# Order of TensorE's and VectorE's work in a Fourier transform stage: inverse rows first, spectral products between the steps of the unfolding

## What was changed

TensorE issues `irows` ahead of `cols` in each turn of the loop. Inside `irows` the odd half (x = 1) comes first and has a semaphore of its own, `irows_odd`, on which ScalarE's copy of the odd half waits; the even half increments `irows_mm`. VectorE begins a turn with `unfold`, which waits for both; the first `times` then stands between `unfold` and `turn_sign`, the second between `turn_sign` and `add_halves`.

```diff
+    irows_odd = sem("irows_odd")
@@ TensorE
-            for x in range(2):
+            for x, done in ((1, irows_odd), (0, irows_mm)):
                 z = Z[t % 2][0:2 * H1, :, x * H2:(x + 1) * H2, :].rearrange("p a i c -> p a (i c)")
-                mm = nc.tensor.matmul(ps[3][0:N1, x, 0:W4], idft_rows[0:2 * H1, x * N1:(x + 1) * N1], z,
-                                      start=True, stop=True)
-            mm.then_inc(irows_mm, 1)
+                nc.tensor.matmul(ps[3][0:N1, x, 0:W4], idft_rows[0:2 * H1, x * N1:(x + 1) * N1], z,
+                                 start=True, stop=True).then_inc(done, 1)
@@
         for g in range(NG + 2):
             t = g - NU
+            if 0 <= t - 2 < NT:
+                irows(t - 2)
             if g < NG:
                 cols(g)
-            if 0 <= t - 2 < NT:
-                irows(t - 2)
             if 0 <= t - 1 < NT:
                 icols(t - 1)
@@ ScalarE
         def after_irows(t):
-            act.wait_ge(irows_mm, t + 1)
+            act.wait_ge(irows_odd, t + 1)
@@ VectorE
         def unfold(t):
             dve.wait_ge(odd_ready, t + 1)
+            dve.wait_ge(irows_mm, t + 1)
@@
         for t in range(NT + 2):
+            if t >= 2:
+                unfold(t - 2)
             if t < NT:
                 times(t, 0)
+            if t >= 2:
+                turn_sign(t - 2)
+            if t < NT:
                 times(t, 1)
             if t >= 2:
-                unfold(t - 2)
-                turn_sign(t - 2)
                 add_halves(t - 2)
             if t < NT:
                 spectrum(t)
```

## The computation

```python
def _attn_ref(x, v, pos_emb, w1, w2):            # B, S, D = 2, 11456, 128
    h_filt = (np.maximum(pos_emb @ w1, 0.0) @ w2) * window
    u = x * v
    L = 2 * S
    Uf = np.fft.rfft(u, n=L, axis=1)
    Hf = np.fft.rfft(h_filt, n=L, axis=0)
    y = np.fft.irfft(Uf * Hf[None, :, :], n=L, axis=1)[:, :S, :]
    return (x * y).astype(np.float32)
```

## The kernel as it stood

| What | Value |
|---|---|
| Time, median of 3 runs | 1880.43 us (1877.85 to 1880.54) |
| The profiled execution: its time | 1881.35 us |
| The profiled execution: its span | 1879.5 us |
| Whole span, busy: TensorE, VectorE, ScalarE, GpSimd | 97%, 77%, 62%, 49% |
| Stretch 400 to 450 us, busy: TensorE, VectorE, ScalarE, GpSimd | 49.71, 49.45, 25.85, 25.37 us of 50 |
| Granted clock of TensorE in that stretch | 1.00 |
| One `after_irows` copy on ScalarE (L500) | 0.54 us |

### Its profile

How to read it: one execution, slowest core, us unless ns; L and a number is a source line. 1 busy time by engine, 2 the same in 40 slices (tenths; PEclk the granted TensorE clock), 3 DMA queues, 4 the chain that set the end, 5 groups by cost and what they waited for, 6 DMA issues and landing times.

```text
span 1879.5 us, 36559 instructions
## 1 busy us (share of the span) xinstructions
PE 1816.0 (97%) x10048; PEld 1444.6 (77%) x10048; DVE 1456.1 (77%) x3289; ACT 1173.3 (62%) x2461; POOL 918.7 (49%) x889
## 2 busy tenths in 40 slices
PE   8999999999988779999999999997999999999998
PEld 5776767767758768888888888876788888888886
DVE  5567999999997677777777777776677777777776
ACT  2885555554534447777777777775566666666665
POOL 2446555555551037777777777774333333333333
PEclk9999999999989979999999999998999999999999
DMA  2003455556865621111111111225211121121221
GB/s 94 1 9 89 109 120 126 123 121 145 183 125 112 132 74 42 47 48 48 46 47 49 47 46 48 49 61 108 63 45 45 45 65 45 45 87 45 84 64 59
DMA packets 233467, 138.26 MB, mean 74 GB/s; under 512 B 142184, under 2 KB 221170, under 8 KB 233250
## 3 DMA queue, kind: packets, MB, share of 16 engines
q1 hardware_dynamic: 211490, 97.46, 22.4%
q0 software_dynamic: 21888, 39.70, 7.6%
HBM read 96.13 MB, written 43.09 MB: 74 GB/s over the span
## 4 chain that ended last, share of the span: by engine, by line
PE 68%; DVE 21%; issue 5%; DMA 2%; POOL 1%; ACT 1%; SPq 1%; POOLq 0%; ACTq 0%; DVEq 0%
PE ps L1581 18%; PE ps L1585 17%; PE ps L1582 17%; DVE POOLED L597 6%; DVE ps L606 3%; PE ps L413 3%; PE ps L426 3%; PE ps L1755 2%; DVE POOLED L642 2%; DVE POOLED L613 2%; DVE POOLED L632 2%; DVE POOLED L630 2%; PE ps L1207 1%; PE ps L2289 1%; PE ps L2267 1%
## 5 line engine op out<-in xcount | busy, mean ns | idle before, releaser
L2503 POOL DMA_INDIRECT out<-moe_o,moe_idx x192 | 187.6, 977 | 383.5 <-DVE moe_o L2428 330.9
L2418 DVE SCALAR_TENSOR_TENSOR moe_h_lo<-ps,moe_h_hi 128x512 fp32r<-128x512 f32 x384 | 259.9, 688 | 120.3 <-ACT moe_h_hi L2352 113.2
L1581 PE MATMUL ps<-moe_x_hi,moe_w_hi 128*128 128x512 f32 x760 | 306.6, 403 | 4.4 <-DVE moe_w_lo L2391 2.2
L1581 PE MATMUL ps<-moe_h_hi,moe_w_hi 128*128 128x512 f32 x760 | 305.2, 402 | 0.0
L1585 PE MATMUL ps<-moe_h_lo,moe_w_hi 128*128 128x512 f32 x760 | 298.0, 392 | 0.7 <-DVE moe_h_lo L1959 0.4
L1585 PE MATMUL ps<-moe_x_lo,moe_w_hi 128*128 128x512 f32 x760 | 298.0, 392 | 0.0
L2352 ACT ACTIVATE moe_h_hi<-ps 128x512 fp32r<-128x512 f32 x384 | 230.0, 599 | 108.4 <-PE ps L1585 100.0
L1582 PE MATMUL ps<-moe_x_hi,moe_w_lo 128*128 128x512 f32 x760 | 296.9, 391 | 0.0
L1582 PE MATMUL ps<-moe_h_hi,moe_w_lo 128*128 128x512 f32 x760 | 296.6, 390 | 0.0
L1959 DVE SCALAR_TENSOR_TENSOR moe_h_lo<-ps,moe_h_hi 128x512 fp32r<-128x512 f32 x376 | 256.8, 689 | 35.1 <-ACT moe_h_hi L1843 28.9
L1843 ACT ACTIVATE moe_h_hi<-ps 128x512 fp32r<-128x512 f32 x376 | 225.7, 604 | 83.0 <-PE ps L1585 68.1
(11 more groups left out here) (257 smaller groups left out, 3206.2 us busy)
## 6 DMA issues: line engine op xcount, KB each, us to landing
moe_x<-rows SPq DMA_DIRECT2D x49, 260.0 KB
X<-in_x SPq DMA_DIRECT2D x64, 192.5 KB, 5.1
V<-in_v SPq DMA_DIRECT2D x64, 192.5 KB, 4.2
XF<-in_xf SPq DMA_DIRECT2D x64, 192.5 KB, 2.6
moe_w_raw<-in_moe_w SPq DMA_DIRECT2D x24, 512.0 KB, 4.3
SPEC<-attention SPq DMA_DIRECT2D x23, 512.0 KB, 7.6
attention<-POOLED SPq DMA_DIRECT2D x48, 220.0 KB
rows<-moe_out,moe_r_idx POOLq DMA_INDIRECT x196
```

The source lines that it names most:

```text
L1581: nc.tensor.matmul(o, hi, m_hi, start=start, stop=False)
L2418: nc.vector.scalar_tensor_tensor(out=h_lo[c][:], in0=ph[c % 4][:], scalar=0.0, in1=h_hi[c][:].bitcast(F32), op0=ALU.max, op1=ALU.subtract) ...
L2503: pool.indirect_dma_start(dst, bass.IndirectOffsetOnAxis(ap=idx[:, a:a + 1].bitcast(U32), axis=0), o[:, a, :], None, bounds_check=last_row ...
```

## On the chip

Run time went up by 0.51%.

| | Median us | Runs, range |
|---|---|---|
| Before | 1880.46 | 5, 1877.85 to 1882.54 |
| With the change | 1890.32 | 5, 1889.18 to 1893.73 |

The change makes the kernel slower by half a per cent: the ratio is 1.0051, with a 95% interval of 1.004 to 1.0062. The profiled execution has a span of 1887.4 us, against 1879.5.

A forecast was written before the change was run, and what follows sets the result against it. The prediction took a loop of waits through ScalarE to bound the data loop: 4.22 + 3.51 + 0.76 + 4.55 = 13.04 us over two turns, 6.52 against 6.37. Over 64 turns that adds about 10 us: 1890 us, range 1874 to 1898.

The forecast's parts named there:

- VectorE's gain: VectorE in the data loop: products filling the gaps before the sign and the sum save about 0.24 us a turn, to 6.13.
- The loop through ScalarE: Data loop, forward rows through ScalarE's copies, unfolding, sum and inverse rows to the next rows: 13.04 us over two turns, 6.52 each.
- The second loop: Data loop, inverse rows, forward columns, both products and the sum of the halves: asks for 6.42 us or so.
- The early signal of the odd half: ScalarE's copy of the odd inverse rows: its early signal gains nothing, as ScalarE, not TensorE, comes last before that copy.
- The number of turns: Data loop: 64 turns at 0.15 us each give about 10 us more; the other stages stay as they are.

## Looking back

### Why the prediction was right

**The cause.** The change made the kernel 9.9 us slower (1880.46 to 1890.32) because it closes a loop of waits through ScalarE that asks for more time than a turn took before. A turn here is the time from one sum of the halves (the last step of the unfolding on VectorE) to the next. TensorE now does the inverse rows of unit t-2 right behind the forward rows of the next unit. ScalarE must take its copies after the forward rows first, then the odd half of the inverse rows, and only then can VectorE unfold. From there the loop goes over both products to the sum, whose end frees the PSUM tile for the next inverse rows, and TensorE's fixed order leads to the next forward rows. The trace after adds up to 4.30 + 3.50 + 0.76 + 4.51 = 13.07 us for two turns, 6.53 a turn, against 6.37 before, in 58 regular turns (in the five behind them, 37.6 us in both kernels, the next stage has begun); they alternate between 6.40 and 6.66. With nothing changed but ScalarE's order, the odd half copied ahead of the copies after the forward rows, the changed kernel took 1882.6 us beside 1880.71 of the kernel before, and its turn was 6.40: of the 9.9 us 1.9 are left. That shows the cause of about 8 of the 9.9 us.

**VectorE's gain: right, and not used.** I had read from the kernel before that the sign and the sum each wait for the instruction ahead of them to drain, 0.12 us each, so that filling both gaps would take its turn from 6.37 to 6.13. In the trace after, the distances are the short ones, but a wait for ScalarE stands ahead of each unfolding, 0.20 and 0.46 us in turn. The same two gaps filled with other work, the orders of the other engines left alone (first product, unfold, second product, sign, half of the spectrum, sum), gave turns of 6.12 us and 1864.86 us against 1881.76. The saving is there; the new order of TensorE, together with ScalarE's old one, took it and more.

**The loop through ScalarE: right, 13.04 us forecast, 13.06 measured.** I had added it up from the forward rows to the unfolding 4.22, to the sum 3.51, to the inverse rows 0.76 and to the next forward rows 4.55. Two terms were off by little, in opposite directions: the copy of the odd half doesn't overlap with the copy before it (4.30 instead of 4.22), and from the inverse rows to the next forward rows it is 4.51. That the total came within 0.02 us is in part luck.

**The second loop: right.** I had put inverse rows, forward columns, both products and the sum at 6.42 us. With ScalarE's order changed the turn was 6.40, and the first product waited 0.18 us for the columns, as that loop asks. With VectorE's old order and TensorE's new one, all of the unfolding stands in that loop, and the turn was 7.71 us (1962.63 us in a single run).

**The early signal of the odd half: wrong.** I had written that it gains nothing, since ScalarE comes last before that copy anyway. With the copy waiting for both halves again, all else as in the change, the kernel took 1897.15 us, 6 to 7 us more than the change. The step failed in more than one way. In the regular turns of the change the copy starts 1.57 and 1.84 us after the inverse rows in turn, and both halves take 1.73: in every second turn ScalarE would have come before TensorE. I hadn't asked what the next shorter loop becomes when a signal comes later: inverse rows (both halves, 1.73), copy (0.58), unfolding to sum (3.50), signal (0.75), 6.56 us in a single turn, just above the 6.53 of the loop over two. That is worth 1.7 us. And I had looked at the regular turns only: in the five irregular ones at the end the kernel without the early signal took 41.1 us instead of 37.6. The rest of its loss isn't explained.

**The number of turns: 64 taken, 58 of them regular.** I had taken 64 turns at 0.15 us, 9.6 us. In fact 58 turns at 0.16 gave 9.3, and the five irregular ones behind them gave nothing (37.6 us before and after). Too many turns and too small a step nearly cancelled. The rest of the 9.9 lies outside the loop or in the spread between runs (1877.85 to 1882.54 us before), so a forecast that met the median to 0.3 us was in part lucky.

**What I got wrong on the way.** After the result I took TensorE's new order for a part that could be undone alone, with a gain (1868 us expected). With it undone alone the kernel took 1919.13 us: VectorE's second product stands late in the new order, forward columns wait for it, the inverse rows stand behind them, and the unfolding behind those, 1.19 + 1.51 + 1.75 + 2.54 = 6.99 us a turn. So TensorE's new order was not a mistake beside VectorE's; it is what VectorE's order, with both products behind the unfolding, calls for.

### What to carry to other kernels

When engines hand work round in fixed orders, write down each loop of waits with the number of turns that it spans, and divide; a reordering that shortens the busiest engine pays only if the longest of the other loops stays under its old turn, and in full only if it stays under the new one. Turns that alternate in length are a hint to a loop over two, as here. To fill gaps behind dependent instructions, take work that no other engine is kept waiting for, and look at what the neighbour engine does at that moment: here, with the other engines' orders untouched, the same two gaps gave minus 16.9 us when filled with the second product and half of the spectrum, and plus 10 when the odd fold, which then met GpSimd's even fold, stood in for the second product.

### What the runs showed of the hardware

A VectorE instruction with both inputs in SBUF can stand still for a GpSimd instruction that reads SBUF too. With the odd fold moved into the first gap of the kernel before, the fold, 0.61 us by itself, took 1.08 to 1.10 us: it started 0.62 us before GpSimd's even fold ended and ended 0.48 us after that end (409.59 and 409.11), as if it had done hardly any of its work in between. The same is seen in the kernel before and in the changed one, where GpSimd's long instructions of the next stage (2.7 to 3.6 us, reading SBUF) stretch VectorE's of 0.60 us to between 2.9 and 3.7, each ending 0.46 to 0.48 us behind GpSimd's. It shows as a longer instruction and not as a wait, and it makes one turn 8 us longer. Instructions of VectorE with an input in PSUM ran beside GpSimd at their usual length (a product, 1.05 us, at the same time as the even fold), and one with both inputs in SBUF took its usual 0.60 us beside a GpSimd memset of 5.00 us, which only writes. The Trainium skill, page "SBUF — State Buffer", section "Who interferes with whom", says that a VectorE instruction with two SBUF inputs contends with a GpSimd instruction that reads SBUF, and calls the ports that the two share an exclusive lock. The traces agree: in each of these pairs the VectorE instruction started second and ended only 0.46 to 0.48 us behind GpSimd's.

A VectorE instruction that waits for the one directly ahead started 0.65 us after it, one of the same size that doesn't wait 0.52 to 0.53 us after it. The Trainium skill, page "VectorE: DVE Perf Modes", section "The DRAIN you can't avoid", reports a chain of copies that took the same time with a semaphore after each as with one at the end, so that the semaphore costs nothing extra. Here, with other instructions than copies, the pairs with a wait cost 0.12 us more than those without, twice a turn, and the kernel in which both gaps are filled has turns shorter by 0.25 us; for this kernel the measurement decides.
